# Row scores of the second pair moved into the head, and attention-time weight loads cut into quarters

**Trace summary.** How to read it: one execution, slowest core, us unless ns; L and a number is a source line. 1 busy time by engine, 2 the same in 40 slices (tenths; PEclk the granted TensorE clock), 3 DMA queues, 4 the chain that set the end, 5 groups by cost and what they waited for, 6 DMA issues and landing times.

```text
span 1096.6 us, 18105 instructions
## 1 busy us (share of the span) xinstructions
PE 1055.9 (96%) x7404; PEld 993.6 (91%) x7404; DVE 433.9 (40%) x696; ACT 412.0 (38%) x760; POOL 283.1 (26%) x127
## 2 busy tenths in 40 slices
PE   3889998989999999999999999999999999999998
PEld 2879997989999999999999999899889989899897
DVE  5567775765252323232232334523223232232322
ACT  2557776768523223232232322223223232222322
POOL 6687998873460000000000035600000000000000
PEclk9999999999999999999999999999999999999999
DMA  5445544542340000000000003200000000000000
GB/s 196 163 136 168 169 150 155 173 150 75 94 162 9 1 1 0 0 0 0 0 0 0 0 26 128 78 1 29 0 0 29 0 29 0 0 29 0 29 0 29
DMA packets 36368, 60.54 MB, mean 55 GB/s; under 512 B 15712, under 2 KB 18016, under 8 KB 34400
## 3 DMA queue, kind: packets, MB, share of 16 engines
q1 hardware_dynamic: 36320, 59.87, 16.8%
HBM read 50.46 MB, written 4.79 MB: 50 GB/s over the span
## 4 chain that ended last, share of the span: by engine, by line
PE 83%; DMA 6%; DVE 3%; SPq 2%; POOL 2%; ACT 2%; issue 1%; ACTq 0%; DVEq 0%
PE ps L722 34%; PE ps L741 18%; PE ps L736 17%; PE ps L592 4%; DMA vr<-vin 3%; PE ps L556 3%; PE ps L586 2%; PE ps L496 1%; PE ps L558 1%; DVE hm L919 1%; PE ps L622 1%; PE ps L546 1%; DVE wout_h L975 1%; DMA w_stage<-w_in 1%; DVE pl L930 1%
## 5 line engine op out<-in xcount | busy, mean ns | idle before, releaser
L722 PE MATMUL ps<-xs_h,win_l 128*128 128x384 f32 x768 | 258.6, 337 | 1.4 <-DVE xs_l L979 1.4
L722 PE MATMUL ps<-xs_h,win_h 128*128 128x384 f32 x768 | 257.6, 335 | 0.0
L722 PE MATMUL ps<-xs_l,win_h 128*128 128x384 f32 x768 | 257.2, 335 | 0.0
L884 ACT ACTIVATE g_h<-ps 128x384 fp32r<-128x384 f32 x192 | 94.4, 492 | 307.8 <-PE ps L741 135.1
L878 ACT ACTIVATE act<-ps 128x384 f32<-128x384 f32 x192 | 94.4, 492 | 247.3 <-PE ps L722 247.3
L722 PEld LDWEIGHTS ps<-xs_h,win_l 128*128 128x128 f32 x768 | 144.2, 188 | 7.5 <-issue 3.9
L722 PEld LDWEIGHTS ps<-xs_l,win_h 128*128 128x128 f32 x768 | 144.2, 188 | 3.5
L722 PEld LDWEIGHTS ps<-xs_h,win_h 128*128 128x128 f32 x768 | 144.1, 188 | 0.0
L919 DVE TENSOR_REDUCE hm<-ps 128x2 f32<-128x576 f32 x144 | 108.5, 756 | 61.5 <-PE ps L496 54.5
L736 PE MATMUL ps<-g_h,wout_l 128*128 128x384 f32 x384 | 128.3, 334 | 0.9 <-DVE g_l L1020 0.9
L736 PE MATMUL ps<-g_h,wout_h 128*128 128x384 f32 x384 | 128.3, 334 | 0.0
(11 more groups left out here) (86 smaller groups left out, 1600.3 us busy)
## 6 DMA issues: line engine op xcount, KB each, us to landing
raw<-qk SPq DMA_DIRECT2D x15, 1152.0 KB, 6.7
w_stage<-w_in SPq DMA_DIRECT2D x8, 1024.0 KB, 5.1
w_stage<-w_out SPq DMA_DIRECT2D x8, 1024.0 KB, 5.5
v<-vfull SPq DMA_DIRECT2D x16, 384.0 KB, 4.0
R<-inverse_sums SPq DMA_DIRECT2D x32, 144.0 KB, 3.1
out<-ostage SPq DMA_DIRECT2D x5, 768.0 KB, 3.5
vr<-vin SPq DMA_DIRECT2D x16, 192.0 KB, 6.5
ev<-ev SPq DMA_DIRECT2D x16, 144.0 KB, 2.3
```

Of the source, the lines that this page charges most:

```text
L722: last = mm(o, w[g][:, kk, c:c + 128], x[:, kk, :], start=(n == 0), stop=(n == 11))
L884: nc.scalar.activation(g_h[f % 2][:, :], ps[:, 4 + f % 4, 0:TN], ACT.Copy, scale=(1.0, 0.5)[L]).then_inc(s_gh, 1)
```

**Starting point.**

| what | before |
|---|---|
| time, median of 3 runs | 1104.18 us |
| the profiled execution, and its span | 1098.5 us, 1096.6 us |
| PE, DVE, ACT, POOL busy | 96%, 40%, 38%, 26% |
| PE busy in 0 to 15, 15 to 30, 30 to 45 us | 2.69, 9.79, 12.27 us |
| PE busy in 180 to 190 and 230 to 240 us | 6.42 and 7.00 of 10 us |
| PE busy in the other 10 us windows from 100 to 260 us | 9.62 to 10.00 us |
| issue of a whole weight piece (L320) | 43.88, 63.89, 174.45, 225.61 us |
| PE idle before scores (L556) at 76.20, 187.85, 237.45 us | 2.14, 3.58, 3.00 us |
| issue of the store of inverse sums (L307), once a pair, from the one at 94.90 us | 94.90, 111.07, 126.00, 140.69, 156.16, 171.40, 190.29, 206.19, 221.13, 239.67 us |

**Computes.**

```python
q_rot, k_rot = rotate(q), rotate(k)          # (4, 8, 576, 64)
scores = scale * q_rot @ k_rot.T             # per head
scores = scores - np.max(scores, axis=-1, keepdims=True)
attn = np.exp(scores)
attn = attn / (np.sum(attn, axis=-1, keepdims=True) + 1e-09)
x = (attn @ v) reshaped to (2304, 512)
h = x @ w_in;   x = (h - tanh(h)) @ w_out    # w_in (512, 2048), w_out (2048, 512)
h = x @ w_in2;  x = (h * sigmoid(h)) @ w_out2
```

**Modification.** Three row scores of pair 1, (1,0), (1,1) and (1,2), are emitted after the transpose of pair 0's maxima and ahead of pair 0's first scores, in banks 4, 2, 4; later row scores move up one place, and the two half steps of pair 1's rest row scores go from S7 and S8 to S6 and S7. GpSimd rotates pair 1 before it makes the low parts of pair 0. SyncE stores the rows of pair 0 before it copies the low diagonal blocks and loads pair 2. The weights are loaded in quarters of 256 KB: one in each of pairs 0 to 11 (pieces 0, 1, 2), and the four of piece 3 in pair 13.

```diff
-        PLACES = ["S0", "S1", "B5", "RA", "RB", "A0", "S4", "B1", "S5", "S6", "S7", "S8", "A5"]
-        X_RAMP = [{"S0": 1, "S1": 2, "RB": 1, "A0": 1, "S4": 1, "S5": 1, "S6": 1},
+        PLACES = ["head", "S0", "S1", "B5", "RA", "RB", "A0", "S4", "B1", "S5", "S6", "S7", "S8", "A5"]
+        X_RAMP = [{"head": 3, "S1": 1, "RB": 1, "A0": 1, "S4": 1, "S5": 1},
...
-        X_REST = [("S7", "S8")] + [("RA", "RB")] * (PAIRS - 2)
+        X_REST = [("S6", "S7")] + [("RA", "RB")] * (PAIRS - 2)
...
+        HEAD = dict(zip(x_places[0, "head"], (XB, 2, XB)))
...
-        W_LOAD = {0: 0, 1: 1, 8: 2, 11: 3}
+        W_LOAD = {n: [(n // 4, n % 4)] for n in range(12)}
+        W_LOAD[13] = [(3, q) for q in range(4)]
+
+        def staged(w, q):
+
+            return 64 * (w // 2) + 16 * (q + 1) if w < 4 else 128 + 16 * (w // 2 - 1)
...
             def load_w(w):
+                sp.wait_ge(s_wl, w - 1)
+                sp.dma_start(stage[w % 2][:, :, :], w_src[w]).then_inc(s_ws[w % 2], 16)
+
+            def load_w_quarter(w, q):
                 if w >= 2:
                     sp.wait_ge(s_wl, w - 1)
-                sp.dma_start(stage[w % 2][:, :, :], w_src[w]).then_inc(s_ws[w % 2], 16)
+                sp.dma_start(stage[w % 2][:, q, :], w_src[w][:, q, :]).then_inc(s_ws[w % 2], 16)
...
             copy_blocks(0, slice(QH, KH + 1, 2), s_h0)
+            max_rows(0)
             sp.wait_ge(s_lq, 1)
             copy_blocks(0, slice(QL, KL + 1, 2), s_bd[0])
             load(2)
-            max_rows(0)
...
-                if n in W_LOAD:
-                    load_w(W_LOAD[n])
+                for w, q in W_LOAD.get(n, ()):
+                    load_w_quarter(w, q)
...
-            qk_low(0)
             for t in s_tab:
                 pool.wait_ge(t, 16)
             rope_scale(1)
             rope_add(1)
+            qk_low(0)
             v_low(0)
...
-                    pe.wait_ge(s_mx, x_at[x] - (1 if n == 0 and j < 7 else 0))
+                    pe.wait_ge(s_mx, x_at[x] - (1 if (n == 0 and j < 7) or x in HEAD else 0))
...
+                if g == 1:
+                    pe.wait_ge(s_mx, x_at[1, 1] + 1)
...
             max_transpose(0, XB).then_inc(s_tm, 1)
+            for x in HEAD:
+                row_scores(x, HEAD[x])
...
-                sc.wait_ge(s_ws[w % 2], 16 * (w // 2 + 1))
+                sc.wait_ge(s_ws[w % 2], staged(w, q))
...
             row_max((0, 9), 2)
+            for x in HEAD:
+                row_max(x, HEAD[x])
```

More of the change, by code:

```diff
@@ L967, in weight_high @@
                 g, kind = (w // 2) % NG, w % 2
-                dve.wait_ge(s_ws[w % 2], 16 * (w // 2 + 1))
+                dve.wait_ge(s_ws[w % 2], staged(w, 3))
                 if w == 4:
```

**Estimate beforehand.** TensorE was taken to bound the kernel (PE 96% busy), so only its idle stretches could be won. Head 1 us plus quarters 8.7 us minus 5.7 us paid back gave about 4 us: 1100.2 us, likely 1096.5 to 1104.5.

**Outcome.** The kernel now needs 0.6% less time.

The change takes 1095.86 us (median of 7 runs, 1092.89 to 1098.78) beside 1102.21 us of the kernel before (7 runs, 1098.71 to 1105.56). The ratio is 0.994, 95% interval 0.9921 to 0.9959: faster by 6.4 us, clear of noise. The four runs of before that came on top of the first three lowered its median from 1104.18 to 1102.21 us, so 2 us of the distance to the forecast's starting point are no effect of the change.

What follows compares the result with a forecast made beforehand.

Steps and rivals of the forecast that it cites:

- quarter loads take 8.7 us of TensorE's waits away: Split V loads queued behind whole weight loads: quarters remove TensorE's idle of 2.14, 3.58 and 3.00 us, 8.7 us won.
- the head is worth 1 us: First pairs: three row scores fill the wait for the stored maxima, last row scores move earlier; net about 1 us won.
- gave 5 to 6 us back: A quarter ahead of the V load in every pair up to the twelfth; most of nine pairs from the third pay.
- the three counted on: TensorE's idle stretches of 2.14, 3.58 and 3.00 us, where V loads land late behind whole weight loads; quarters take them away.
- the premise that only idle stretches can be won: Whole kernel: TensorE bounds it, PE 96% busy, so only its idle stretches can be won.
- some 0.7 us a pair: Chain of waits in most of the nine pairs from the third on: a quarter costs about 0.7 us each.
- 2.73 us wait ahead of the second pair's transpose: TensorE's idle in the first pair; most of it goes because the last row scores move one place earlier.
- 1.3 us for the first scores' delay: First pair: row scores start only some 0.6 us before the rows land, delaying the first scores by about 1.3 us.
- 0.7 us charged for the third pair's late rotation: Third pair's load is issued some 7 us later and may hold its copy for 0.7 us.
- The way to the other side: Every pair pays a full microsecond and later head rows are not made up: 12 + 1.5 against 8.7, near 1109 us.

**Why the prediction was wrong, point by point.**

The forecast was 4 us faster, 1100.2 us, with a range from 1096.5 to 1104.5 us. The direction was right, and 1095.86 us lies 0.6 us below the range. Two steps of it failed: that quarter loads take 8.7 us of TensorE's waits away (0.3 us went, and the gain came with the clock), and that the head is worth 1 us (2.3 us).

**The main cause of the outcome.** 3.8 of the 6.4 us come with the weight loads cut into quarters (with them alone the kernel took 1098.0 us where before took 1101.8 us), and about 2.3 us with the head, the three early row scores and the last maximum of the second pair one place earlier (the head alone took 1099.6 us). The 3.8 us aren't idle time won, as far as the profiles show it: TensorE's waits for VectorE's low parts are 9.2 us with the quarters alone and 9.5 us before. They go with a higher granted clock, 0.997 where it was 0.994 in the medians, by estimate 3.3 us. Most of the waits stay because the weight loads still stand ahead of the V load in SyncE's single queue, and this is shown twice, with 3.9 and 4.4 us of waits left: the whole loads of before, issued behind the V load, took 1090.4 us, and the change's quarters, issued behind it, 1087.6 us.

**Quarters: the sum nearly right, the step behind it wrong.** The forecast took 8.7 us of TensorE's idle time away and gave 5 to 6 us back, since a quarter now stands ahead of V in each of the first twelve pairs: 3 us won. With the quarters alone 3.8 us were measured (1.5 to 5.3 us by the interval). But the step that quarters take the idle time away failed: in their profile TensorE's waits for VectorE's low parts sum to 9.2 us where they were 9.5 us before, nine instead of five. Of the three counted on, 2.14, 3.58 and 3.00 us, there are 1.07, 2.95 and 1.99 us left. Ahead of the second the V load took 9.18 us behind a quarter, and 9.75 us behind the whole piece; ahead of the third the issue of a spread took 1.92 us, and 2.03 us before the change, where 0.60 us is usual. What rose is the granted clock, from 0.994 to 0.997 in the medians of the executions, by estimate 3.3 us. The forecast began with the premise that only idle stretches can be won and had no term for the clock. What it gave back, some 0.7 us a pair, was of the right size for the ordinary pairs (four periods between stores of inverse sums, from the fourth on, take 62.5 us after the change and 60.3 us before, 0.55 us a pair). Moved behind V, the same quarters leave 4.4 us of such waits and a clock of 0.9995, and the kernel took 8 us less than the change. That the clock carries the gain of the quarters is read from these numbers, one profile of each kernel among them; no run changed the clock alone, the profile of before is 3.3 us under its kernel's median, and why the quarters raise the clock stays open.

**Head: the term most mis-sized.** It stood in the sum with 1 us. It was worth 2.3 us alone (0.1 to 3.9 us by the interval), and 2.1 us on top of the quarters. The forecast counted on the 2.73 us wait ahead of the second pair's transpose, of which 2.19 us did go, but charged 1.3 us for the first scores' delay. The first scores did start 1.08 us later, and it cost nothing: the rest scores stood at 26.51 us where they had stood at 26.56 us. Ahead of them TensorE waited for VectorE in both kernels, 1.04 us for a row maximum before and 0.97 us for a low part after the change. That idle time was in the trace before and was not read: a delay ahead of a wait that ends elsewhere is absorbed. The 0.7 us charged for the third pair's late rotation was about right (TensorE waits 0.65 us there). The wait ahead of the transpose also had a price beyond its idle time: behind it TensorE's granted clock fell. The window from 42 to 44 us (columns as in the last section) is, before,

```profile
42.00:44.00 2.00, 2.00 (x14) 1.68 (x11) 0.00 (x0) 0.00 (x0) 2.00 (x2) 0.50 0.07 17
```

and after the change

```profile
42.00:44.00 2.00, 2.00 (x32) 2.00 (x34) 0.80 (x2) 1.19 (x2) 2.00 (x2) 1.00 0.35 73
```

With 0.86 and 0.78 in the windows on either side this is by estimate 1.7 us of full clock in the profile before, and none after the change. The fall stands there in all four profiles that have the wait of 2.7 us or more, and in none of the four without it. Not all of it is kept: the change's profile has three later falls and that of before one, and by the mean clock of the executions (0.9947 with the head alone, 0.9936 before) the clock makes up by estimate 1.2 of the head's 2.3 us. Undoing only the step that brings the last maximum forward cost 3.8 us, so nothing of the head's gain is left without it.

**The starting point.** The forecast subtracted from 1104.18 us, the median of three runs; over seven it is 1102.21 us. From there, with 3 us for the quarters and 2.3 us in place of 1 us for the head, the sum is 1096.9 us, inside the range. So 0.6 us outside the range is in part the luck of three runs; that the quarters' term came out near its size although its idle time stayed is luck too.

**The way to the other side** was a full microsecond lost in every pair with a quarter, to 1109 us. The toll of the place ahead of the V load is of that order in all, some 8 us. The kernel came out faster all the same: the head won 2.3 us where this way had it lose 1.5 us, and the granted clock rose from 0.994 to 0.997.

**The order of the queue.** A V load of 192 KB that is issued last lands after 9.75 us behind 1 MB of weights and is taken up 5.95 us after its issue once the weights are behind it. The Trainium skill, "DMA: Bandwidth & Descriptors", section "Queues, rings and completion order", says that each DMA engine consumes the descriptors of one issuing engine's row in ring order, and these two traces agree. The 9.18 us behind a quarter show that the bytes ahead don't set the time alone.

**What to carry to other kernels.**

On a queue like SyncE's here, first put the transfer that an engine waits for next; cutting the bulky one ahead of it only spreads its cost. Moving a bulky load back by one place was worth 11 us here, cutting it in four 4 us, and these came with the clock and not with shorter waits. When work is put into an idle stretch, look for the next wait behind it: if that ends elsewhere, the delay is free, and what decides is which later wait the freed place shortens. A wait of TensorE can cost more than its length: read the granted clock behind it as well.

**What the runs showed of the hardware that was not expected.**

TensorE's mean granted clock went, by and large, with the kernels' times (medians over the executions):

| kernel | granted clock | time |
|---|---|---|
| before (29 executions) | 0.994 | 1101.8 us |
| head alone | 0.9945 | 1099.6 us |
| quarters alone | 0.997 | 1098.0 us |
| quarters and head, but the last maximum late | 0.996 | 1099.6 us |
| the change | 0.997 | 1095.9 us |
| whole loads behind V | 0.998 | 1090.4 us |
| before (11 executions, beside the next two) | 0.993 | 1100.6 us |
| whole loads behind V, with the head | 0.9985 | 1089.0 us |
| quarters behind V, with the head | 0.9995 | 1087.6 us |

A step of 0.001 is by estimate 1.1 us, so the clock makes up about half of the change's 6.4 us by the medians, and 4.4 us by the means (0.9976 and 0.9936). Among executions of one and the same kernel a step of 0.001 goes with 0.9 us (least squares over the 101 executions, correlation 0.6), close to that estimate. The place where it is lost can be seen. Behind the wait that ends at 72.73 us, the change's trace, in windows of 2 us (window, its length, busy time of PE, PEld, DVE, ACT, POOL, granted clock, DMA share, GB/s), has

```profile
72.00:74.00 2.00, 1.18 (x14) 0.96 (x16) 1.51 (x3) 1.11 (x3) 2.00 (x2) 1.00 0.19 43
74.00:76.00 2.00, 1.68 (x18) 1.30 (x15) 1.82 (x5) 1.77 (x4) 2.00 (x2) 0.78 0.01 2
76.00:78.00 2.00, 2.00 (x14) 1.71 (x14) 1.23 (x2) 0.00 (x0) 2.00 (x3) 0.50 0.29 57
78.00:80.00 2.00, 2.00 (x24) 1.71 (x22) 0.50 (x2) 0.45 (x1) 1.64 (x1) 0.87 0.47 100
80.00:82.00 2.00, 2.00 (x32) 1.90 (x30) 1.67 (x3) 1.68 (x4) 0.00 (x0) 1.00 0.97 263
```

At a granted clock of 0.50, 1.2 GHz, PE is busy all the time and does 14 matmuls where it does 32 at 2.4 GHz. "TensorE: Matmul & The Clock Gate" of the Trainium skill has these two levels, in "What's actually happening", and this trace agrees. It isn't every stall: in the trace before, the windows from 75 to 100 us, behind the wait of 2.14 us, and from 234 to 260 us, around that of 3.00 us, kept 1.00. So which stall lowers the clock isn't foreseen from its length alone.

V loads are late at times without any weight load. In the kernel with the head alone, pair 10, the DMA issues (KB each, us to landing) have

```profile
vr<-vin SPq DMA_DIRECT2D x1, 192.0 KB, 8.9
```

where the pair before has

```profile
vr<-vin SPq DMA_DIRECT2D x1, 192.0 KB, 6.2
```

with the same transfers around it. And the second spread's issue in pair 11 took 2.03 us before, 1.92 us with the quarters alone, 2.08 us after the change and 1.93 us with the whole loads behind V, where it takes 0.60 us in most pairs. What makes these late was not found.
